# Attention and two gated MLPs on one core: w_in's layer for two token blocks in seven block products, with combinations of w_in kept in DRAM

## The diff under test

Two blocks of 512 tokens (a pair) are worked together. x of a pair is cut in four (block 0 or 1, lower or upper half of d_model), and w_in's columns for step m and step m + 8 likewise. The four slices of h that belong to them are built by Winograd's form of Strassen's scheme from seven products of 2 slices of d_model each (42 matmuls) instead of eight (48). So a pair has 8 windows with 42 matmuls for h.

- Of weights, the seven products need a11, a12, a22 and four sums s1 to s4. GpSimd makes them and splits all eight pages (a21 too, for the tail) during stage A; they go to DRAM (`combos`). In stage B, seven pages of 256 KB a window come back through a ring of 14 pages.
- Of x, they need four sums (`x_add`, DVE) and seven splits `xc` (`x_round` on ACT, `x_rest` on DVE), once for a pair.
- Product 0 goes into an `ab` bank and is copied out by ACT before product 2 adds to the same bank, and so on for products 2 and 4; two products go into an `att` bank `z`, one into the `att` bank `y`. DVE makes three sums of the parts.
- The four slices of h of a window: two (block 1's) go through `mid` at once, with their 24 matmuls spread among the products of the next window; two (block 0's) stay in `keep` as float32, and after the 8 windows of the pair they go through `mid` in 16 steps of 12 matmuls (`kept`), during which the x of the next pair is loaded and split.
- w_out2 is loaded and split into `wbig` during the windows of the first pair. The tail has the same number of matmuls as before. Stage B is written out in full, without loops.

```diff
-STG = 3
+STG = 5
...
+        comb = sb("comb", [P, 4, 2, P])
+        comb_in = sb("comb_in", [P, 2, KC, P])
...
+        keep = sb("keep", [P, MB, UNIT], at=place["wb"])
...
+        combos_dram = nc.dram_tensor("combos", (MA, 8, P, UNIT), F32, kind="Internal").ap()
...
-        REST = [("sw", v) for v in range(HELD, B * MA)] + [("wc", k) for k in range(MA)] \
-            + [("win", n) for n in range(MB)] + [("wb", k) for k in range(MA)]
-        W_WC, W_WIN, W_WB = (REST.index((kind, 0)) for kind in ("wc", "win", "wb"))
-
-
-        FED = [[W_WIN - 1]] + [[W_WIN + 2 * m, W_WIN + 2 * m + 1] for m in range(MA)] \
-            + [[W_WB + k] for k in range(MA)] + [[]] * (MB - MA - 1)
+        REST = [("sw", v) for v in range(HELD, B * MA)]
+        NREST = len(REST)
+        OUT_UNITS = [m + MA * half for m in range(MA) for half in range(2)]
+        PAIRS = B // 2
+        PRODUCTS = (("x", 0, True), ("z", 1, True), ("x", 2, False), ("z", 3, False),
+                    ("x", 4, False), ("y", 5, True), ("x", 6, False))
...
+            def prepare_win(slot):
+                m, what = slot // 4, slot % 4
+                if m < MA:
+                    if what == 0:
+                        if m > 0:
+                            store_combos(m - 1, 1)
+                        load_win(m)
+                    elif what == 2:
+                        store_combos(m, 0)
+                elif m == MA and what == 0:
+                    store_combos(m - 1, 1)
...
+            for n in range(STG):
+                pool.wait_ge(stored[n], DMA * len(range(n, 2 * PIECES, STG)))
+            for m in range(MA):
+                pool.wait_ge(win_in, 2 * DMA * (m + 1))
+                a11, a12 = comb_in[:, 0, 0:2, :], comb_in[:, 0, 2:4, :]
+                a21, a22 = comb_in[:, 1, 0:2, :], comb_in[:, 1, 2:4, :]
+                s1, s2, s3, s4 = (comb[:, i] for i in range(4))
+                pool.tensor_tensor(s1, a21, a22, ALU.add).then_inc(comb_added, 1)
+                pool.tensor_tensor(s3, a11, a21, ALU.subtract).then_inc(comb_added, 1)
+                pool.wait_ge(comb_added, 4 * m + 2)
+                pool.tensor_tensor(s2, s1, a11, ALU.subtract).then_inc(comb_added, 1)
+                pool.wait_ge(comb_added, 4 * m + 3)
+                pool.tensor_tensor(s4, a12, s2, ALU.subtract).then_inc(comb_added, 1)
+                pool.wait_ge(comb_added, 4 * m + 4)
+                for half, four in enumerate(((a11, s1, s2, s4), (s3, a12, a22, a21))):
+                    n = 2 * m + half
+                    if n > 0:
+                        pool.wait_ge(combos_stored, DMA * n)
+                    for i, a in enumerate(four):
+                        pool.tensor_copy(comb_out[:, i, 0], a).then_inc(comb_hi, 1)
+                    for i, a in enumerate(four):
+                        pool.wait_ge(comb_hi, 4 * n + i + 1)
+                        pool.tensor_tensor(comb_out[:, i, 1], a, comb_out[:, i, 0].bitcast(F32),
+                                           ALU.subtract).then_inc(comb_lo, 1)
...
+            def window(q, m):
+                n = first_of(q, m)
+                mine = part[n % 2]
+                xbank = ab[:, n % 2, :]
...
+                act.wait_ge(xbank_done, 4 * n + 1)
...
+                act.activation(mine[:, 0, :], xbank, ACT.Copy).then_inc(part_copied, 1)
+                act.wait_ge(zbank_done, 2 * n + 1)
+                act.activation(mine[:, 1, :], att[:, 1, :], ACT.Copy).then_inc(part_copied, 1)
...
+                act.wait_ge(xbank_done, 4 * n + 2)
+                act.activation(mine[:, 2, :], xbank, ACT.Copy).then_inc(part_copied, 1)
+                if q == 0:
+                    for u in range(3 * m, min(3 * m + 3, 2 * MA)):
+                        out_unit(u)
+                act.wait_ge(part_summed, 3 * n + 1)
...
+                act.activation(keep[:, MB - 1 - 2 * m, :], mine[:, 2, :], ACT.Relu, bias=three[:, 0:1])\
+                    .then_inc(h_relu, 1)
+                act.wait_ge(xbank_done, 4 * n + 3)
+                act.activation(mine[:, 3, :], xbank, ACT.Copy).then_inc(part_copied, 1)
+                act.wait_ge(part_summed, 3 * n + 2)
+                act.activation(keep[:, MB - 2 - 2 * m, :], mine[:, 3, :], ACT.Relu, bias=three[:, 0:1])\
+                    .then_inc(h_relu, 1)
+                act.wait_ge(part_summed, 3 * n + 3)
...
+                act.activation(left[:, 0, :], mine[:, 0, :], ACT.Relu, bias=three[:, 0:1])\
+                    .then_inc(h_relu, 1)
+                act.wait_ge(xbank_done, 4 * n + 4)
...
+                act.activation(left[:, 1, :], xbank, ACT.Relu, bias=three[:, 0:1]).then_inc(h_relu, 1)
+            def kept(q, j):
...
+                act.wait_ge(g_mul, 4 * MA * (q + 1))
+                act.activation(mid[:, j % 2, 0, :], keep[:, MB - 1 - j, :], ACT.Copy, scale=1.0 / 6.0)\
+                    .then_inc(keep_hi, 1)
...
+            def window(q, m):
+                n = first_of(q, m)
+                mine = part[n % 2]
+                if m == 0 and q > 0:
+                    take_y(2 * q - 1, 1)
+                    take_y(2 * q - 1, 3)
+                elif m > 0:
+                    last_of(q, m - 1)
+                if q == 0:
+                    for u in range(3 * m, min(3 * m + 3, 2 * MA)):
+                        out_unit(u)
+                dve.wait_ge(zbank_done, 2 * n + 2)
+                dve.wait_ge(part_copied, 4 * n + 3)
+                dve.tensor_tensor(mine[:, 2, :], att[:, 1, :], mine[:, 2, :], ALU.add)\
+                    .then_inc(part_summed, 1)
+                dve.wait_ge(part_summed, 3 * n + 1)
+                multiply(keep[:, MB - 1 - 2 * m, :], mine[:, 2, :], 4 * n + 1)
+                dve.wait_ge(part_copied, 4 * n + 4)
+                dve.tensor_tensor(mine[:, 3, :], mine[:, 3, :], mine[:, 1, :], ALU.add)\
+                    .then_inc(part_summed, 1)
+                dve.wait_ge(ybank_done, n + 1)
+                dve.tensor_tensor(mine[:, 0, :], att[:, 0, :], mine[:, 0, :], ALU.add)\
+                    .then_inc(part_summed, 1)
+                dve.wait_ge(part_summed, 3 * n + 3)
+                multiply(keep[:, MB - 2 - 2 * m, :], mine[:, 3, :], 4 * n + 2)
+                multiply(left[:, 0, :], mine[:, 0, :], 4 * n + 3)
...
+                split(0, 4 * n + 3)
+                split_rest(0, 2 * n + 1)
+            def kept(q, j):
+                dve.wait_ge(keep_hi, MB * q + j + 1)
+                dve.scalar_tensor_tensor(mid[:, j % 2, 1, :], keep[:, MB - 1 - j, :], 1.0 / 6.0,
+                                         mid[:, j % 2, 0, :].bitcast(F32), ALU.mult, ALU.subtract)\
+                    .then_inc(g_lo, 1)
...
+            def product(n, i):
+                which, j, fresh = PRODUCTS[i]
+                page = 7 * (n % 2) + i
+                bank = {"x": ab[:, n % 2, :], "y": att[:, 0, :], "z": att[:, 1, :]}[which]
+                pe.wait_ge(ring_full[page], DMA * (n // 2 + 1))
+                if n % MA == 0:
+                    pe.wait_ge(x_lo, 7 * (n // MA) + i + 1)
+                for k in range(2):
+                    for nth, (w, r) in enumerate(split3(ring[page][:, :, k], xc[j][:, :, k])):
+                        last = pe.matmul(bank, w, r, start=fresh and k == 0 and nth == 0,
+                                         stop=k == 1 and nth == 2, skip_group_check=True)
+                done = {"x": xbank_done, "y": ybank_done, "z": zbank_done}[which]
+                last.then_inc(done, 1)
+            def second(slot, c, o, begin, end, tokens=KC):
+                for nth, (w, r) in enumerate(split3(mid[:, slot], wbig[:, c], slice(o * P, (o + 1) * P))):
+                    last = pe.matmul(acc[:, o, :], w, r, start=begin and nth == 0, stop=end and nth == 2)
+                if end:
+                    last.then_inc(y_done, 1)
+                elif o == tokens - 1:
                     last.then_inc(l5_done, 1)
...
+            for q in range(PAIRS):
+                for m in range(MA):
+                    n = first_of(q, m)
+                    if n == 0:
                         pe.wait_ge(a_copied, MA * (B + 1))
-                    elif first and m == 1:
+                    elif n == 1:
                         pe.wait_ge(ab_mul, MA * (B + 1))
                     else:
-                        pe.wait_ge(g_mul, n - 1)
-                    for k in range(KC):
-                        for i, (w, r) in enumerate(split3(wbig[:, m], xin[par][:, :, k, 0:cols],
-                                                          slice(k * P, (k + 1) * P))):
-                            last = pe.matmul(ab[:, m % 2, 0:cols], w, r, start=k == 0 and i == 0,
-                                             stop=k == KC - 1 and i == 2)
-                    last.then_inc(h_done, 1)
-                    if m == 0 and first:
+                        pe.wait_ge(g_mul, 4 * (n - 1))
+                    product(n, 0)
+                    if n > 0:
```

(146 more changed lines are left out.)

432 lines of the change are left out of this document (269 added, 163 removed).

## What the kernel has to compute

```python
def _moe_ref(x, w1, w2, w3, w_out):        # d_model 512, d_ff 1024
    a = x @ w1
    b = x @ w2
    h = a * b @ w3
    return (h @ w_out).astype(np.float32)

def _moe2_ref(x, w_in, w_out):             # x 4608x512, w_in 512x2048, w_out 2048x512
    h = x @ w_in
    relu6 = np.clip(h + 3.0, 0.0, 6.0)
    g = h * relu6 / 6.0
    return (g @ w_out).astype(np.float32)
```

## Where the time went without the edit

| | before |
|---|---|
| time, median of 3 | 1306.69 us (1306.08 to 1307.71) |
| the profiled execution's own time | 1308.11 us |
| its span | 1306.3 us |
| PE busy | 1283.6 us (98%), 6080 matmuls |
| DVE busy | 587.8 us (45%) |
| ACT busy | 350.0 us (27%) |
| POOL busy | 1.2 us (0%) |
| moved by DMA | 97.79 MB, mean 75 GB/s |
| chain that ended last | PE 94%, DMA 4%, DVE 1% |

### Profiler output for the unedited kernel

One profiled execution on the slowest core, in us unless ns is written; L12 is line 12 of the kernel. 1 busy time (PEld: TensorE's weight loads), 2 busy tenths in 40 slices (PEclk: granted clock), 3 DMA queues, 4 the chain that ended last, 5 costly groups with the idle time before them and its releaser, 6 DMA issues.

```text
span 1306.3 us, 15801 instructions
## 1 busy us (share of the span) xinstructions
PE 1283.6 (98%) x6080; PEld 1044.5 (80%) x6080; DVE 587.8 (45%) x1073; ACT 350.0 (27%) x613; POOL 1.2 (0%) x7
## 2 busy tenths in 40 slices
PE   7879999999999999999999999999999999999998
PEld 4657777777878788988888888888888888888887
DVE  4556455464655644544433334334333343343343
ACT  5653434332342332422211111112111111121111
POOL 0000000000000000000000000000000000000000
PEclk9989999999999999999999999999999999999999
DMA  8773453423323122530010100100101001000000
GB/s 282 257 238 111 157 173 121 162 82 115 106 94 114 68 64 65 162 107 23 15 50 1 65 1 1 65 1 15 50 0 64 0 0 65 1 21 29 1 33 17
DMA packets 64537, 97.79 MB, mean 75 GB/s; under 512 B 7904, under 2 KB 34528, under 8 KB 62432
## 3 DMA queue, kind: packets, MB, share of 16 engines
q1 hardware_dynamic: 46880, 79.96, 18.7%
q10 hardware_dynamic: 17600, 17.04, 3.7%
HBM read 62.39 MB, written 34.60 MB: 74 GB/s over the span
## 4 chain that ended last, share of the span: by engine, by line
PE 94%; DMA 4%; DVE 1%; ACT 0%; SPq 0%; issue 0%; ACTq 0%
PE ab L1099 28%; PE acc L1075 28%; PE acc L974 14%; PE ab L986 14%; DMA sw_scratch<-stage 3%; PE att L929 2%; PE ab L996 2%; PE acc L959 1%; PE att L911 1%; PE att L893 1%; PE att L920 1%; DMA xT<-in_x_t 1%; PE ab L893 0%; PE att L935 0%; SPq L366 0%; ACT stage L569 0%
## 5 line engine op out<-in xcount | busy, mean ns | idle before, releaser
L1099 PE MATMUL ab<-xin,wbig 128*128 128x512 f32 (+1 forms) x1728 | 394.5, 377 | 0.0
L1099 PEld LDWEIGHTS ab<-xin,wbig 128*128 128x128 f32 x1728 | 313.3, 188 | 61.0
L836 DVE SCALAR_TENSOR_TENSOR left<-left,ab 128x512 f32<-128x512 f32 (+1 forms) x144 | 94.9, 659 | 441.2 <-ACT left L646 441.2
L646 ACT ACTIVATE left<-ab,three 128x512 f32<-128x512 f32 (+1 forms) x144 | 96.0, 666 | 608.6 <-PE ab L1099 608.6
L974 PE MATMUL acc<-mid,wb 128*128 128x512 f32 (+1 forms) x864 | 200.4, 381 | 0.0
L1075 PE MATMUL acc<-wb,mid 128*128 128x512 f32 x816 | 197.0, 389 | 0.4 <-DVE mid L853 0.4
L986 PE MATMUL ab<-at,sw 128*128 128x512 f32 x768 | 197.3, 400 | 0.0
L1075 PE MATMUL acc<-sw,mid 128*128 128x512 f32 x816 | 196.9, 389 | 0.0
L974 PEld LDWEIGHTS acc<-mid,wb 128*128 128x128 f32 x864 | 154.4, 188 | 30.7 <-issue 1.8
L1075 PEld LDWEIGHTS acc<-wb,mid 128*128 128x128 f32 x816 | 152.7, 188 | 32.1 <-DVE mid L853 0.9
L1075 PEld LDWEIGHTS acc<-sw,mid 128*128 128x128 f32 x816 | 152.7, 188 | 31.3
(11 more groups left out here) (74 smaller groups left out, 638.6 us busy)
## 6 DMA issues: line engine op xcount, KB each, us to landing
sw_scratch<-stage ACTq DMA_DIRECT2D x64, 256.0 KB, 5.1
raw<-sw_scratch SPq DMA_DIRECT2D x58, 256.0 KB
xT<-in_x_t SPq DMA_DIRECT2D x8, 1024.0 KB, 6.8
xR<-in_x SPq DMA_DIRECT2D x8, 1024.0 KB, 5.9
x_scratch<-ystage SPq DMA_DIRECT2D x8, 1024.0 KB, 8.2
x2in<-x_scratch SPq DMA_DIRECT2D x8, 1024.0 KB, 6.6
out<-ystage SPq DMA_DIRECT2D x8, 1024.0 KB, 5.0
raw_p<-in_w_t SPq DMA_DIRECT2D x16, 256.0 KB, 4.3
```

The source lines that it names most:

```text
L646: act.activation(left[:, m % 2, 0:cols], ab[:, m % 2, 0:cols], ACT.Relu, bias=three[:, 0:1]).then_inc(h_relu, 1)
L836: dve.scalar_tensor_tensor(left[:, q, 0:cols], left[:, q, 0:cols], 6.0, ab[:, q, 0:cols], ALU.min, ALU.mult).then_inc(g_mul, 1)
L1099: last = pe.matmul(ab[:, m % 2, 0:cols], w, r, start=k == 0 and i == 0, stop=k == KC - 1 and i == 2)
```

## Forecast, written ahead of the run

TensorE alone was taken to bound stage B. 1306.7 - 43.5 (matmuls) + 2 (pair ends) + 2 (entry to stage B) + 1 (GpSimd in stage A) = 1268 us, with 8 chances in 10 between 1261 and 1284.

## On the chip

Change in run time: -3.4%.

| | before | after |
|---|---|---|
| time, median | 1307.2 us (1306.08 to 1309.96, 4 runs) | 1261.82 us (1259.92 to 1266.17, 4 runs) |
| ratio, 95% interval | | 0.9657 (0.9629 to 0.9685) |
| the profiled execution's own time | 1308.11 us | 1259.92 us |
| its span | 1306.3 us | 1258.1 us |
| PE busy, matmuls | 1283.6 us, 6080 | 1235.9 us, 5888 |

The change takes 45.4 us off. DVE, ACT and GpSimd work more, and nearly twice the bytes move.

What follows compares the result with a forecast made beforehand.

Steps and rivals of the forecast that it cites:

- The removed matmuls: Stage B: 6 of 48 matmuls go in each of 32 windows, 192 x 0.2267 us, all on the path: -43.5 us.
- Work of DVE and ACT, and the reused bank: Stage B, per window: DVE about 7.1 us, ACT 4.7, against 20.4 of matmuls; copies of 0.69 us hide behind 1.36 us products.
- The strongest way to the other side: Stage B: the reused bank's chain stops TensorE about 1.6 us in every window, 51 us, giving 1314 us; chance of slower 0.07.
- Ends of pairs: Stage B, four pair ends: chain of about 4 us against 4.1 us available; 0.5 us allowed at each, +2 us.
- Entry to stage B: Entry: x and pages must arrive in 26 us; seven splits and four sums run in the tail: +2 us.
- Late loads of x or of pages: Entry to stage B: 2 MB of x and 3 MB of pages must arrive in 26 us, within the 2 us lost.
- GpSimd beside DVE in stage A: Stage A: GpSimd works beside DVE, busy 122 of 220 us, TensorE without idle: 0 to 3 us lost, +1 in the sum.

## Review

### Why the prediction was right, and what it missed

The forecast was 1268 us within 1261 to 1284; 1261.8 us were measured, near the low end.

- **The removed matmuls (forecast -43.5 us): right, and the main cause.** TensorE's groups of 12 matmuls followed each other every 2.72 us without a gap, and 192 of 6080 matmuls are gone. With one product of every window issued twice, which puts 192 back, the kernel took 1305.3 us, 43.5 us more. In stage B of the changed kernel one pair of blocks takes 163.2 us, 720 matmuls of 0.2267 us.
- **Work of DVE and ACT, and the reused bank (forecast: hidden): right.** DVE's busy time rose by 73 us and ACT's by 118 us, and TensorE waits for them at the entry to stage B and in its tail alone. With every copy out of the bank doubled, 60 us more of ACT's time, the kernel took 1265.9 us and the stretch that holds stage B grew by 2.6 us. The strongest way to the other side, a stop of 1.6 us in every window, did not occur at all.
- **Ends of pairs (forecast +2 us): mis-sized, measured 0.** From the sixth product of a window to the first matmul of w_out2 that needs it lie a sum, two multiplies, a relu and two splits. The prediction put them at about 4 us against 4.1 us available at a pair's end, and allowed 0.5 us at each of four ends. The sizes were nearly right, and a chain that fits costs nothing: the split is done 0.3 to 0.4 us ahead of its matmul and 0.1 to 0.2 us ahead of that matmul's weight load, and there is no stop. The first window of a pair has the same 4.1 us, which the prediction did not say, and is the tighter place. It is a narrow pass: with one relu moved behind a copy of 0.6 us, TensorE waited 0.67 us at the end of every pair and the start of every later one, and the kernel took 1268.9 us.
- **Entry to stage B (forecast +2 us): right in size by luck, not in cause.** From the tail of stage A to the end 41.25 us were gained instead of 43.5, so 2.3 us were lost. By the distances between the starts of matmuls, 1.2 us is a stop in the first window, where TensorE waits for a copy behind three splits of w_out2 in ACT's and DVE's queues, and 0.2 us the first group of w_out2's matmuls behind it. That is 1.4 us at the entry. Another 0.7 us is the first step of the tail of stage B, which lost the group of 12 that it had hidden behind and for which no term stood, and 0.1 us the last split of all; 0.1 us is left open. Late loads of x or of pages, which the prediction had named, did not show. With one of the three splits moved out of the first window the wait fell from 0.9 to 0.3 us and the stretch to the end by 0.6 us.
- **GpSimd beside DVE in stage A (forecast +1 us): mis-sized, measured 0.** With an eighth of GpSimd's work the kernel took 1262.0 us, the same.
- **The step that was missing: the staging buffers, three to five.** The diff's first lines stood in no term. In the kernel before ACT waited 17.8 us in the first 110 us for stores out of three buffers, and TensorE waited for ACT. The old kernel with five buffers took 1303.3 us instead of 1308.2; the changed kernel with three took 1268.5 instead of 1261.8. That is 5 to 7 us, and it is why the time lies at the low end. That the changed kernel with three buffers meets the forecast of 1268 us is in part luck: 3 us were allowed for pair ends and GpSimd, which cost 0, while 1308.2 us of before in those runs, less 43.5, plus 2.3, is 1267.0, and 1.5 us of the measured 1268.5 stand in no term.

Together: -43.5 for the matmuls, +2.3 in stage B and its edges, -4.9 for the buffers is -46.1 us; 45.4 us were measured. Streaming the combinations instead of holding w_in costs nothing: with pages loaded for two windows only, 63 MB less, the stretch that holds stage B took 736.82 us, exactly as with them.

### What to carry to other kernels

When one engine has no gaps, a change that removes its instructions is worth their count times their distance, and the added work on the others is judged by the tightest place of each chain, not by busy time: the slack there was 0.12 us, and a reordering that looked harmless cost 6.8 us. Measure slack to the weight load, where the waited-for result is a weight, and not to the matmul. The share of a wait on the critical chain is not what its removal saves: 35 us of stores on the chain gave 5 to 7, because other loads stood behind them. Price every hunk of a diff, the constant at the top too: the two extra buffers gave a tenth of the gain. To judge effects of 1 us where runs differ by 3, measure in the trace from one event that both kernels have.

### What the runs showed of the hardware

GpSimd slowed DVE by operands. Beside GpSimd's work, DVE's subtraction of two SBUF tensors of 128x512 took 813 ns instead of 693 on average and its copy from SBUF 507 instead of 427; with one operand in PSUM it took 688 ns with GpSimd and 687 without. Operations that ran wholly beside GpSimd's took 973 ns (15 subtractions), 607 ns (13 copies) and 688 ns (16 with an operand in PSUM). Reductions that read one SBUF tensor were not slowed either: 673 to 686 ns beside GpSimd (6 of them), 679 and 686 without. With an eighth of GpSimd's work, in the same stretch, the mean of the subtraction fell from 813 to 704 ns and that of the copy from 507 to 437. The Trainium skill, page "VectorE: DVE Perf Modes", section "Two Vector instructions with no wait between them", says that an instruction with two SBUF tensor inputs reads one of them, and an instruction in a 2-port perf mode its input, through "the second SBUF read interface, shared with GpSimd". That the subtraction of two SBUF tensors was slowed, and the one with an operand in PSUM and the reductions were not, agrees with it; in which mode the copy ran, no run here shows.

A stop of TensorE took more than the idle time that the view of waits gives. Where it gives 0.90 us, the matmuls on both sides started 1.29 us apart and the next one 0.34 us later, instead of 0.227 twice: 1.17 us lost. Where it gives 0.67 us, the distances were 1.06 and 0.34 us: 0.95 us lost. The weight load, which in the stream starts 0.22 us ahead of its matmul, started together with it at such a place (both at 566.39 us).

Matmuls of 512 columns, each with weights of its own, were 226.7 ns apart at a granted clock of 1.00, the 2.4 GHz level. The Trainium skill, page "TensorE: Matmul & The Clock Gate", section "Back-to-back issue gap", gives about 216 ns for 512 columns as the gap of an isolated matmul, and about 131 ns for a sustained stream of weight loads and matmuls. This case is such a stream, in fp32r, and its matmuls came 5% slower than the first figure and never near the second: the measurement decides, and it held with the stream of pages on and off.
